# The order of numerator, denominator and the copy of a transposed x in a fused causal mix and two feed-forward kernels

## What was changed

In every step VectorE now does both numerator instructions before the denominator (before, the odd steps had the denominator first). In a block's last step ScalarE does its three reads of `h2` ahead of the copy of the transposed x, and VectorE does the first numerator instruction, then the low part of x, then the second numerator instruction and the denominator. GpSimd's mix is paced by ScalarE's absolute value alone.

```diff
@@ mix (GpSimd) @@
                 if paced and at in MIX_PACE:
                     step = MIX_PACE.index(at)
-                    eng.wait_ge(s_den if step % 2 == 0 else s_abs, (b - 2) * STEPS + step + 1)
+                    eng.wait_ge(s_abs, (b - 2) * STEPS + step + 1)
@@ body (ScalarE) @@
                 for i in range(STEPS):
+                    if i > 0 and have(b - 1):
+                        square(b - 1, i - 1)
+                        slope(b - 1, i - 1)
+                        scaled_abs(b - 1, i - 1)
                     if i == STEPS - 1 and have(b + 1):
                         split_hi(h1, xa_hi[0], xb_hl[0], b + 1, s_t1, s_x1_hi)
                     if i == STEPS - 1 and have(b - 2):
                         act.wait_ge(s_stored, 16 * (b - 1))
-                    if i > 0 and have(b - 1):
-                        square(b - 1, i - 1)
-                        slope(b - 1, i - 1)
-                        scaled_abs(b - 1, i - 1)
@@ body (VectorE) @@
                 for i in range(STEPS):
+                    if i > 0 and have(b - 1):
+                        numerator_start(b - 1, i - 1)
                     if i == STEPS - 1 and have(b + 1):
                         split_lo(h1, xa_hi[0], xa_lo[0], xb_hl[0], b + 1, s_x1_hi, s_x1_lo)
                     if i > 0 and have(b - 1):
-
-                        if i % 2 == 1:
-                            denominator(b - 1, i - 1)
-                        numerator_start(b - 1, i - 1)
                         numerator_end(b - 1, i - 1)
-                        if i % 2 == 0:
-                            denominator(b - 1, i - 1)
+                        denominator(b - 1, i - 1)
```

## What the kernel has to compute

```python
def reference(x, weight_gen, w_in1, w_out1, w_in2, w_out2, a, b):   # cut to what matters
    w = softmax(weight_gen, axis=-1)                       # 2 x 4096 x 8 heads x 7 taps
    x = causal_sum_over_7_taps(w, x).reshape(8192, 192)
    h = x @ w_in1                                          # 192 -> 2048
    x = (h * sigmoid(h)) @ w_out1                          # 2048 -> 192
    h = x @ w_in2
    P = a[0] + a[1] * h + a[2] * h**2 + a[3] * h**3
    Q = 1.0 + abs(b[0]) * abs(h) + abs(b[1]) * h**2
    return (P / (Q + 1e-6)) @ w_out2
```

## Baseline

| | before |
|---|---|
| time, median of 3 (lowest to highest) | 1351.82 us (1349.43 to 1356.23) |
| profiled execution, its span | 1348.14 us, 1346.3 us |
| granted TensorE clock, share of full | 0.996 |
| PE busy | 1290.8 us, 96% |
| DVE busy | 1098.1 us, 82% |
| ACT busy | 1009.9 us, 75% |
| POOL busy | 360.2 us, 27% |
| numerator L684, mean of one | 1217 ns |
| numerator L690, mean of one | 1280 ns |
| denominator L699, mean of one | 1516 ns |

### Its profile

One profiled execution on the slowest core, in us unless ns is written; L12 is line 12 of the kernel. 1 busy time (PEld: TensorE's weight loads), 2 busy tenths in 40 slices (PEclk: granted clock), 3 DMA queues, 4 the chain that ended last, 5 costly groups with the idle time before them and its releaser, 6 DMA issues.

```text
span 1346.3 us, 18028 instructions
## 1 busy us (share of the span) xinstructions
PE 1290.8 (96%) x6848; PEld 1168.4 (87%) x6848; DVE 1098.1 (82%) x939; ACT 1009.9 (75%) x1012; POOL 360.2 (27%) x218
## 2 busy tenths in 40 slices
PE   3999999999999999999999999999999999999888
PEld 2988898889989899888989989899888988989777
DVE  7668878787887878878788887878778788787997
ACT  3487787777787777877877877877877877878874
POOL 1724131331412324131331412324032241310000
PEclk9999999999999999999999999999999999999999
DMA  9400000000000001000000000000000000000000
GB/s 257 104 1 30 1 12 30 12 29 0 12 29 12 29 0 41 0 12 29 12 29 0 12 29 12 29 0 29 12 12 29 12 29 0 12 0 12 1 1 24
DMA packets 10372, 31.46 MB, mean 23 GB/s; under 512 B 1012, under 2 KB 5490, under 8 KB 9712
## 3 DMA queue, kind: packets, MB, share of 16 engines
q1 hardware_dynamic: 10352, 31.19, 7.5%
HBM read 24.89 MB, written 6.29 MB: 23 GB/s over the span
## 4 chain that ended last, share of the span: by engine, by line
PE 67%; ACT 16%; DVE 9%; issue 7%; DMA 0%; ACTq 0%; SPq 0%; DVEq 0%
PE h L387 33%; PE y L398 32%; ACT num L547 4%; ACT den L554 3%; DVE num L684 3%; DVE num L690 3%; ACT inv L562 2%; ACT L530 1%; ACT L562 1%; ACT sq L537 1%; ACT x_b_hl L524 1%; ACT y2s L581 1%; PE y L365 1%; DVE den L699 1%; DMA late_g<-in_x_dram 0%
## 5 line engine op out<-in xcount | busy, mean ns | idle before, releaser
L274 POOL TENSOR_TENSOR late_g<-late_g 128x768 f32<-128x768 f32 x105 | 172.4, 1648 | 773.5 <-DVE den L699 563.0
L398 PE MATMUL y<-wout,g 128*128 128x192 f32 x2048 | 353.5, 326 | 0.0
L398 PEld LDWEIGHTS y<-wout,g 128*128 128x128 f32 x2048 | 338.1, 190 | 8.9
L398 PE MATMUL y<-wout,num 128*128 128x192 f32 x1920 | 333.4, 327 | 3.2 <-DVE num L718 2.3
L398 PEld LDWEIGHTS y<-wout,num 128*128 128x128 f32 x1920 | 316.8, 191 | 4.3 <-DVE num L718 2.9
L699 DVE SCALAR_TENSOR_TENSOR den<-sq,babs,den 128x1024 f32<-128x1024 f32 x128 | 194.0, 1516 | 110.3 <-ACT den L554 109.8
L530 ACT ACTIVATE g<-h 128x1024 f32<-128x1024 f32 x128 | 131.5, 1028 | 169.0 <-PE h L387 162.5
L706 DVE SCALAR_TENSOR_TENSOR den<-den,inv 128x1024 f32<-128x1024 f32 x127 | 180.4, 1456 | 33.6 <-ACT inv L567 33.5
L387 PE MATMUL h<-x_a_hi,win_a_hi 128*128 128x512 f32 x504 | 179.1, 437 | 24.8 <-DVE num L690 19.6
L684 DVE TENSOR_TENSOR num<-num,h 128x1024 f32<-128x1024 f32 x124 | 150.9, 1217 | 56.7 <-ACT den L554 55.3
L537 ACT ACTIVATE sq<-h 128x1024 f32<-128x1024 f32 x124 | 126.7, 1022 | 80.6 <-PE h L387 80.2
(11 more groups left out here) (87 smaller groups left out, 1136.7 us busy)
## 6 DMA issues: line engine op xcount, KB each, us to landing
late_g<-in_x_dram SPq DMA_DIRECT2D x14, 960.0 KB
out_dram<-y2s SPq DMA_DIRECT2D x15, 384.0 KB, 2.3
wout<-in_moe_w_out_dram SPq DMA_DIRECT2D x2, 1536.0 KB, 21.3
late_g<-in_weight_gen_dram SPq DMA_DIRECT2D x1, 1568.0 KB, 21.6
num<-in_moe_w_in_dram SPq DMA_DIRECT2D x1, 1024.0 KB, 10.3
num<-in_moe_w_in_dram SPq DMA_DIRECT2D x2, 512.0 KB, 13.6
den<-in_moe_w_in_dram SPq DMA_DIRECT2D x1, 1024.0 KB, 13.4
den<-in_moe_w_in_dram SPq DMA_DIRECT2D x2, 512.0 KB, 17.1
```

The lines of the kernel that those rows point to most:

```text
L274: eng.tensor_tensor(dst.rearrange("p j (h g) -> p j h g", g=G), rows[:, k:k + J, :].rearrange("p j (h g) -> p j h g", g=G), w.rearrange("p ...
L398: last = nc.tensor.matmul(y[:, j // 2, (j % 2) * D:(j % 2 + 1) * D], g[:, q * NT + j * P:q * NT + (j + 1) * P], wout[n][:, f, :], start=(f ...
```

## A guess before measuring

TensorE, busy for 96% of the span, was taken to set the time. Odd-step delays of say 1.7 us each made 5 us per block, about 75 us over 15 blocks, giving 1425 us, between 1392 and 1446.

## On the chip

Slower: a run takes 8.1% more time than it did.

The changed kernel took 1461.03 us (median of 4, 1458.8 to 1462.71), the kernel before 1350.62 us (median of 4): a ratio of 1.081, 95% interval 1.077 to 1.086. The profiled execution has a span of 1460.6 us, 114.3 us more than before, at a mean granted TensorE clock of 0.979 (before 0.996).

What follows compares the result with a forecast made beforehand.

Steps and rivals of the forecast that it cites:

- Main cause: Steps 1, 3 and 5: denominator behind the numerator starts about 2.5 us later, delaying ScalarE's second root by about 1.5 us.
- The waits: Steps 1, 3 and 5 of each block: late second root costs TensorE 0.9 to 2.3 us each, say 1.7.
- GpSimd beside the denominator: Odd steps: GpSimd, released by the absolute value, overlaps the denominator and stretches it from 1.28 us by 0.8 us.
- The last step: Each block's last step: h reads and first numerator come earlier, x's low part later; 0 to 0.3 us won per block.
- The step that failed: Whole kernel: odd steps' delays less slack added up as TensorE's loss, 5 us per block, about 75 us over 15 blocks.

## Looking back

### Why the prediction was right in direction and mechanism, and too small

The forecast was 1425 us (1392 to 1446), slower; measured were 1461 us.

**Main cause: right.** The change put VectorE's denominator behind the two numerator instructions in the odd steps. ScalarE's second reciprocal root needs that denominator, and everything behind the root on ScalarE, down to the next step's reads of h, is on the path to TensorE. With that order alone put into the kernel before, the time was 1422 us, 73 of the 110 us; with that order alone taken out of the changed kernel, it was 1346.8 us. So it carries the loss: the other two parts of the change, GpSimd's earlier start and the new last step, together cost nothing without it and 37 us on top of it.

**The waits: right in sum.** The forecast let each odd step's late denominator cost TensorE 0.9 to 2.3 us of waiting in the step behind it, 5 us per block and about 75 us over 15 blocks. In a middle block TensorE stood idle for 6.03 us (88.63 less 82.60 us busy) after 1.06 us before: 4.97 us more. Over the whole span its idle time grew by 77.8 us; part of that lies in the first blocks and at the end, where the waits for the silu's result grew from 2.4 to 10.5 us, which the forecast didn't count. The full set of three waits stands in 13 blocks and not in 15, so that the total fits so well is in part luck. The three waits of a block were 1.46 us in step 2, 2.42 us in step 4 and 1.75 us in step 6, so step 4 lies a little above the forecast's span. Its chain holds ScalarE's copy of y2, the finished output of part 2, as well, and the forecast had itself read that this pair had only 0.1 us of slack, but it took a mean of 1.7 us for all three.

**GpSimd beside the denominator: right in size.** The forecast put the stretching of a denominator by a GpSimd operation at 0.8 us; the denominator took 2.13 us instead of 1.28 us in step 3. With the order alone (GpSimd waiting for the denominator) a middle block is 85.83 us long; with GpSimd's earlier start and the new last step as well it is 88.63 us. Of these 2.80 us, 1.55 us are the clock, below, and 0.5 and 0.8 us are the stretches up to steps 2 and 4, in which the denominator is stretched. It is a cost of the two together: with the denominator first, GpSimd's earlier start left the time at 1346.8 us.

**The last step: right.** The forecast was 0 to 0.3 us won per block; the stretch over the last step lasts 24.40 us after 24.42 us before, and with this part alone the kernel took 1345.87 us, 0.3% less than before. The gain that the change could have had, the last step's wait of about 1 us for the numerator, went two ways: 0.4 us are still waits, 0.3 us of them for the low part of x (`x_b_hl`), and TensorE's busy time in the stretch grew from 23.45 to 23.98 us at the full clock. Why it grew is not shown.

**The step that failed: the sum took a wait of TensorE to cost its own length and no more.** It added up how late the numerator comes, and put what the waits do to TensorE's own work at nothing. But TensorE's busy time grew by 36.5 us for the same matmuls, about what separates 1461 from 1425 us.

The larger part is the clock. Behind the 2.42 us wait in step 4 of a middle block the granted clock was 0.57 over the next in-projection, which took 3.97 us instead of 2.42 us: 1.55 us more. The clock fell like this behind ten of 13 such waits, and once behind one of the shorter waits of step 6 (1.75 us). When the copy of y2, which stands on ScalarE in front of this wait, was moved into ScalarE's idle time, the wait in step 4 became 1.75 us, the clock stayed at 1.00 through all these blocks, TensorE's busy time fell by 22.7 us, and the time fell by 32.9 us to 1428.16 us, close to the forecast. So 22.7 of the 36.5 us come and go with the clock. Why the clock held behind three waits that were just as long, and fell behind one of 1.75 us, the runs don't show.

The other 13.8 us of busy time are still there in that kernel, whose mean granted clock, 0.996, is that of the kernel before. The kernel with the order alone has 13.3 us more busy time than the kernel before too, at a mean granted clock of 0.992. This part was not taken apart; it may lie in matmuls that start again after a wait, which is not shown.

### What to carry to other kernels

When two results of one engine have different consumers, do first the one whose consumer stands at the head of another in-order engine's queue; the engine that waits in the end can be two hand-overs away. Before an instruction is moved back, follow the consumer's queue to the bottleneck engine and look for the step with no slack: it takes the whole delay. A new wait of TensorE can cost more than its length, so look at the granted clock of the stretch behind it, in several blocks and not in one, and shorten the longest wait first.

### What the runs showed of the hardware

- TensorE's granted clock fell behind the longest of the regular waits, but not each time. In the changed kernel it was 0.57 to 0.65 over the 3.97 us behind ten of 13 waits of 2.40 to 2.44 us, and 1.00 behind the other three; it was 0.65 behind one of 13 waits of 1.20 to 1.75 us, and 1.00 behind all 13 of 1.46 and 1.47 us. In the kernel with the earlier copy of y2, with regular waits of up to 1.75 us, it was 1.00 from 111 to 1330 us. What decides it for a single wait is not shown. The Trainium skill, page "TensorE: Matmul & The Clock Gate", section "What's actually happening", gives the two levels, 1.2 and 2.4 GHz; the 0.57 here agrees with it as a mean over a stretch with both levels.
- VectorE's denominator, with both large inputs in SBUF, ended 1.08 us after the end of the GpSimd operation that had begun before it: 813.20 and 814.28 us in step 3. So 1.08 of the 1.28 us that it takes alone came behind that operation. The numerator instructions, one input of which is in PSUM, took 1.22 and 1.28 us beside GpSimd as without it. With the denominator first again and GpSimd paced by the absolute value, the denominator started 0.15 us ahead of the GpSimd operation and took its 1.28 us, and the GpSimd operation took 2.54 instead of 1.55 us. The Trainium skill, page "SBUF — State Buffer", section "Who interferes with whom", says that such a VectorE instruction and a GpSimd instruction that reads SBUF shut each other out, the one that issues first going first; the traces agree in the main, with these numbers.
